# The last slot of the second mixture of experts: its transposes placed between two halves of the sums of the slot ahead

## The chip, the cores and the metric

The kernel runs on one core of one Trainium2 chip. The metric is the device time of one execution in microseconds (us); lower is better. The figure that counts is the median of several executions.

## What is computed

Three stages follow one another. The first is an attention of tokens and states in both directions; the second a mixture of experts in which every expert works on every row; the third, which this change touches, a routed mixture in which each row goes to one expert:

```python
def _moe2_ref(x, w_gate, w_output_gate, w1, w2):      # x is 2176 x 512, 8 experts, F = 1024
    logits = x @ w_gate
    e_idx = np.argmax(logits, axis=1)
    ...
    for e in range(E):
        mask = e_idx == e
        h = np.maximum(x[mask] @ w1[e], 0.0)
        ye = h @ w2[e]
        out[mask] = gate_w[mask, None] * eom[mask, e, None] * ye
```

All products are made in float32 quality from pairs of a high and a low part, as hi\*hi + hi\*lo + lo\*hi: three matmuls for each product.

## The kernel before, in words

The program has one hand-written stream of instructions for each engine, and the streams meet in semaphores alone. The third stage sorts the rows by expert into slots of 128 rows. A slot has one expert. How many slots there are is known only on the chip (here 20, numbers 0 to 19), so slots 0 to 2 are written out, the pairs of slots from 3 on stand in a loop with an `If` on a flag from memory (`pair_on`, lines 1074 to 1076 on TensorE), and the last slot, `end`, is written out behind the loop. The loop has room for 10 pairs; here 8 are on (slots 3 to 18), and two turns find their flag off.

For a slot `s` the work goes like this:

- GpSimd gathers its 128 rows; TensorE transposes them into PSUM bank 0 (`slot_transposes`, line 1014); ScalarE copies the high part (`high_xgT`, line 1388) and VectorE makes the low part (`low_xgT`, line 1821).
- `slot_hidden` (TensorE, lines 1020 to 1036): 24 matmuls with w1 into banks 1 and 2. Line 1022 forms the value of a wait, line 1025 is one of its waits, lines 1033 to 1035 are the matmuls.
- ScalarE takes the relu of banks 1 and 2 into `hs` (`relu_h`, line 1392).
- `slot_hidden_transposes` (TensorE, line 1043): 8 transposes of `hs` into banks 3 and 4.
- ScalarE writes the high part `hsTh` (`high_hsT`, line 1396), VectorE the low part `hsTl` (`low_hsT`, line 1827).
- `slot_output` (TensorE, lines 1047 to 1059): 24 matmuls with w2 into bank 5, in eight groups of three (lines 1056, 1057, 1058).
- VectorE scales the sum into `ys` (`scale_y`, line 1834), GpSimd scatters `ys` to the output (line 556).

In the loop TensorE works on two slots in turn: the hidden products of slot s, the row transposes of slot s + 1, the output sums of slot s - 1, the h transposes of slot s. So the ScalarE and VectorE steps on `hsT` of one slot run beside the hidden products of the next. `hsTh` and `hsTl` exist once.

Numbers that steer the code come from memory into registers: `load_of(s)` (line 1018) reads which of the loaded experts slot s uses, and line 1087 reads `last_slot`, from which `end` follows. These are instructions of TensorE's sequencer, which also issues the matmuls, in the order of the program. Behind the loop stands, on TensorE:

```python
            end = pe.value_load(last_slot[0:1, 0:1], min_val=0, max_val=SLOTS - 4) + 3
            slot_hidden(end, load_of(end))
            load = load_of(end - 1)
            slot_output(end - 1, load)
            load = load_of(end)
            slot_hidden_transposes(end)
            slot_output(end, load)
```

and on VectorE `scale_y(end - 1)`, `low_hsT(end)`, `scale_y(end)`, in this order. The expert weights are loaded by SyncE and split into high and low parts by ScalarE (line 1380) and VectorE (line 1817) inside the slots.

Of the kernel before, what the change touches and what calls it, by code (L numbers as in the profile page):

```python
# [4 lines left out]
F32 = mybir.dt.float32  # L5
F32R = mybir.dt.float32r
I32 = mybir.dt.int32
U32 = mybir.dt.uint32
ALU = mybir.AluOpType
ACT = mybir.ActivationFunctionType  # L10
# [3 lines left out]
def attention_then_two_moes(nc, x, state, w_gate, w1, w2, r_gate, r_out_gate, r_w1, r_w2, out, x2_rows):  # L14
# [3 lines left out]
    P = 128  # L18
    B, H, S, DH = x.shape
    NS = state.shape[2]  # L20
    D = H * DH
# [49 lines left out]
    with ctx:  # L71
# [8 lines left out]
        def place(name, shape, dt=F32, offset=None):  # L80
            size = 4
            for n in shape[1:]:
                size *= n
            if offset is None:
                offset = at[0]
                at[0] += (size + 31) // 32 * 32
                assert at[0] <= base + ARENA, name
            return nc.alloc_sbuf_tensor_at(name, shape, dt, offset=offset), offset
# [70 lines left out]
        def moe2(name, shape, dt=F32):  # L159
            t, o = place(name, shape, dt, m_at[0])  # L160
            size = 4
            for n in shape[1:]:
                size *= n
            m_at[0] = o + (size + 31) // 32 * 32
            assert m_at[0] <= m_at[1], name
            return t
# [3 lines left out]
        hs = moe2("hs", [P, F])  # L170
        hsTh = moe2("hsTh", [P, CF, P], F32R)
        hsTl = moe2("hsTl", [P, CF, P], F32R)
        xgTh = moe2("xgTh", [P, CD, P], F32R)
        xgTl = moe2("xgTl", [P, CD, P], F32R)
        ys = moe2("ys", [P, 2, D])
# [3 lines left out]
        pair_on = moe2("pair_on", [P, SLOTS // 2], I32)  # L179
        last_slot = moe2("last_slot", [P, 1], I32)  # L180
        load_tab = moe2("load_tab", [P, 2, E], I32)
        src_row = moe2("src_row", [P, SLOTS], U32)
        dst_row = moe2("dst_row", [P, SLOTS], U32)

# [416 lines left out]
        def _(pe):  # L601
# [415 lines left out]
            def load_of(s):  # L1017
                return pe.value_load(slot_load[0:1, s:s + 1] if isinstance(s, int) else slot_load[0:1, bass.ds(s, 1)],
                                     min_val=0, max_val=E - 1)

            def slot_hidden(s, load):
                pe.wait_ge(split1_lo, load * 4 + 4)
                pe.wait_ge(xgT_lo, s + 1)
                if not (isinstance(s, int) and s == 0):
                    pe.wait_ge(hs_ready, s)
                hi = pe.snap((load % 2) * (4 * WHALF))
                lo = pe.snap(hi + WHALF)
                for c in range(CD):
                    for half in range(2):
                        o = PS[:, 1 + half, :]  # L1030
                        w_hi = wsplit[:, bass.ds(hi + (c * F + half * BANK), BANK)]
                        w_lo = wsplit[:, bass.ds(lo + (c * F + half * BANK), BANK)]
                        mm(o, xgTh[:, c, :], w_hi, start=(c == 0), stop=False)  # L1033
                        mm(o, xgTh[:, c, :], w_lo, start=False, stop=False)  # L1034
                        last = mm(o, xgTl[:, c, :], w_hi, start=False, stop=(c == CD - 1))  # L1035
                last.then_inc(hs_done, 1)

            def slot_hidden_transposes(s):
                pe.wait_ge(hs_ready, s + 1)
                if not (isinstance(s, int) and s == 0):  # L1040
                    pe.wait_ge(hsT_lo, s)
                for c in range(CF):
                    last = tr(PS[:, 3 + c // 4, (c % 4) * P:(c % 4 + 1) * P], hs[:, c * P:(c + 1) * P], ident[:, :])  # L1043
                last.then_inc(hsT_done, 1)

            def slot_output(s, load):
                pe.wait_ge(split2_lo, load * 4 + 4)
                pe.wait_ge(hsT_lo, s + 1)
                if not (isinstance(s, int) and s < 1):
                    pe.wait_ge(ys_ready, s)  # L1050
                hi = pe.snap((load % 2) * (4 * WHALF) + 2 * WHALF)
                lo = pe.snap(hi + WHALF)
                for c in range(CF):
                    w_hi = wsplit[:, bass.ds(hi + c * D, D)]
                    w_lo = wsplit[:, bass.ds(lo + c * D, D)]
                    mm(PS[:, 5, :], hsTh[:, c, :], w_hi, start=(c == 0), stop=False)  # L1056
                    mm(PS[:, 5, :], hsTh[:, c, :], w_lo, start=False, stop=False)  # L1057
                    last = mm(PS[:, 5, :], hsTl[:, c, :], w_hi, start=False, stop=(c == CF - 1))  # L1058
                last.then_inc(slot_done, 1)

            slot_transposes(0, 0)
            pe.wait_ge(routed, 1)
# [4 lines left out]
            for s in (1, 2):  # L1067
                slot_hidden(s, load)
                load = load_of(s - 1)
                slot_transposes(s + 1, 1 - s % 2)  # L1070
                slot_output(s - 1, load)
                load = load_of(s + 1)
                slot_hidden_transposes(s)
            with pe.Fori(0, PAIRS_LOOPED) as k:
                on = pe.value_load(pair_on[0:1, bass.ds(k, 1)], min_val=0, max_val=1)
                with pe.If(on):
                    load = load_of(k * 2 + 3)
                    for par in (1, 0):
                        s = k * 2 + (4 - par)
                        slot_hidden(s, load)  # L1080
                        load = load_of(s - 1)
                        slot_transposes(s + 1, 1 - par)
                        slot_output(s - 1, load)
                        if par:
                            load = load_of(s + 1)
                        slot_hidden_transposes(s)
            end = pe.value_load(last_slot[0:1, 0:1], min_val=0, max_val=SLOTS - 4) + 3
            slot_hidden(end, load_of(end))
            load = load_of(end - 1)
            slot_output(end - 1, load)  # L1090
            load = load_of(end)
            slot_hidden_transposes(end)
            slot_output(end, load)


        @block.scalar
        def _(act):
# [293 lines left out]
                act.wait_ge(hs_done, s + 1)  # L1391
                A(hs[:, :].rearrange("p (u n) -> p u n", u=2), PS[:, 1:3, :], ACT.Relu).then_inc(hs_ready, 1)

            def high_hsT(s):
                act.wait_ge(hsT_done, s + 1)
                A(hsTh[:, :, :].rearrange("p (u v) n -> p u (v n)", u=2), PS[:, 3:5, :], ACT.Copy).then_inc(hsT_hi, 1)

            def next_load(s):

# [5 lines left out]
            def slot(s):  # L1405
                last, i, dst = next_load(s)
                with act.If(last):

                    high_split(dst, i, raw1_flat, raw1_loaded, split1_hi)
                relu_h(s)  # L1410
                high_xgT(s + 1)
                high_hsT(s)
                with act.If(last):

                    high_split(dst + 2 * WHALF, i, raw2_flat, raw2_loaded, split2_hi)
# [16 lines left out]
                        slot(k * 2 + (4 - par))  # L1432
            end = act.value_load(last_slot[0:1, 0:1], min_val=0, max_val=SLOTS - 4) + 3
            relu_h(end)
            high_hsT(end)


        @block.vector
        def _(dve):
# [381 lines left out]
                V.tensor_tensor(xgTl[:, :, :], PS[:, 0, :].rearrange("p (c m) -> p c m", c=CD), xgTh[:, :, :].bitcast(F32),  # L1821
                                ALU.subtract).then_inc(xgT_lo, 1)

            def low_hsT(s):
                dve.wait_ge(hsT_hi, s + 1)
                two = lambda v: v.rearrange("p (u v) n -> p u (v n)", u=2)
                V.tensor_tensor(two(hsTl[:, :, :]), PS[:, 3:5, :], two(hsTh[:, :, :].bitcast(F32)), ALU.subtract).then_inc(hsT_lo, 1)

            def scale_y(s, par):
                dve.wait_ge(slot_done, s + 1)  # L1830
                if not (isinstance(s, int) and s < 2):
                    dve.wait_ge(ys_stored[par], slot_dma_value(s, par) - 16)
                weight = slot_tab[:, 1, s:s + 1] if isinstance(s, int) else slot_tab[:, 1, bass.ds(s, 1)]
                V.tensor_scalar(ys[:, par, :], PS[:, 5, :], weight, None, ALU.mult).then_inc(ys_ready, 1)

            def slot(s, par):
                one = lambda v: v[0:1, s:s + 1] if isinstance(s, int) else v[0:1, bass.ds(s, 1)]
                last = dve.value_load(one(slot_last), min_val=0, max_val=1)
                i = dve.snap(dve.value_load(one(slot_load), min_val=0, max_val=E - 1) + 1)
                dst = dve.snap((i % 2) * (4 * WHALF))  # L1840
                with dve.If(last):
                    low_split(dst, i, raw1_flat, split1_hi, split1_lo)
                low_xgT(s + 1)
                if not (isinstance(s, int) and s == 0):
                    scale_y(s - 1, 1 - par)
                low_hsT(s)
                with dve.If(last):
                    low_split(dst + 2 * WHALF, i, raw2_flat, split2_hi, split2_lo)

# [23 lines left out]
            with dve.Fori(0, PAIRS_LOOPED) as k:  # L1873
                on = dve.value_load(pair_on[0:1, bass.ds(k, 1)], min_val=0, max_val=1)
                with dve.If(on):
                    for par in (1, 0):
                        slot(k * 2 + (4 - par), par)
            end = dve.value_load(last_slot[0:1, 0:1], min_val=0, max_val=SLOTS - 4) + 3
            scale_y(end - 1, 0)
            low_hsT(end)  # L1880
            scale_y(end, 1)


# [21 lines left out]
```

## Time and profile before

| | us |
|---|---|
| three executions | 1596.99, 1597.62, 1598.58 (median 1597.62) |
| the profiled execution, its own time | 1597.13 |
| its span, first to last instruction | 1595.4 |
| TensorE busy with matmuls | 1546.5 (97% of the span) |
| VectorE, ScalarE, GpSimd busy | 634.3, 516.2, 59.3 |
| mean granted TensorE clock | 0.985 of full speed |
| third stage's slots, first transposes to the end of the span | 1328 to 1595.4 |

The profiled execution took 0.49 us less than the median. A time in the trace counts from the span's start. PE is TensorE's matmul side, PEld its weight loads, PEldq and PEq its sequencer, DVE is VectorE, ACT ScalarE, POOL GpSimd. PEclk is the clock granted to TensorE as a share of its full 2.4 GHz, so 0.50 is 1.2 GHz. The start of a matmul is recorded, its end is modelled, so the distance from start to start is the measure of its cost.

### The profile page before, as it was taken

How to read it: one execution, taken by the hardware profiler on the slowest of the kernel's cores; microseconds unless marked ns; L12 is line 12 of the kernel's file. 1: busy time of each engine (PE TensorE's matmuls, PEld its weight loads, DVE VectorE, ACT ScalarE, POOL GpSimd, SP SyncE). 2: the span in 40 equal slices, each digit the busy share in tenths (PEclk: the TensorE clock that was granted, in tenths of full speed). 3: DMA queues.
4: the chain of work that ended last, by engine and by line, in shares of the span. 5: the costliest groups of instructions: out<-in, count | busy, mean ns of one | idle time of the engine just before them, and what ended most of it. 6: DMA issues, size and time to landing. Idle time of an engine off the chain costs nothing.

```text
span 1595.4 us, 20511 instructions
## 1 busy us (share of the span) xinstructions
PE 1546.5 (97%) x7280; PEld 1249.8 (78%) x7281; DVE 634.3 (40%) x1017; ACT 516.2 (32%) x875; POOL 59.3 (4%) x81
## 2 busy tenths in 40 slices
PE   5999999999999999999999999999999987999996
PEld 4878778778877887788778778877888876888885
DVE  6555663334233433433343335333432235545221
ACT  5533351233133323422342234123312231534211
POOL 2000000000000000000000000000000001111110
PEclk9999999999999999999999999999999987999998
DMA  8601252234033302431341134122301234534110
GB/s 257 180 14 33 75 183 61 80 92 133 14 106 93 112 21 92 126 87 32 101 132 54 53 106 126 34 79 88 92 27 27 92 132 137 171 122 140 39 46 11
DMA packets 97268, 143.57 MB, mean 90 GB/s; under 512 B 16608, under 2 KB 50400, under 8 KB 97184
## 3 DMA queue, kind: packets, MB, share of 16 engines
q1 hardware_dynamic: 92192, 128.55, 26.0%
q0 software_dynamic: 4160, 12.85, 2.7%
q8 instruction: 53, 0.87, 0.2%
q10 hardware_dynamic: 832, 1.05, 0.2%
q14 instruction: 31, 0.25, 0.0%
HBM read 98.88 MB, written 43.25 MB: 89 GB/s over the span
## 4 chain that ended last, share of the span: by engine, by line
PE 94%; DVE 2%; DMA 1%; ACT 1%; issue 1%; SPq 0%; ACTq 0%; POOL 0%; DVEq 0%; POOLq 0%
PE PS L883 15%; PE PS L884 14%; PE PS L885 14%; PE PS L869 7%; PE PS L871 7%; PE PS L870 7%; PE PS L656 3%; PE PS L1033 2%; PE PS L1056 2%; PE PS L1058 2%; PE PS L1035 2%; PE PS L1057 2%; PE PS L1034 2%; PE PS L1043 1%; PE PS L923 1%; PE PS L645 1%
## 5 line engine op out<-in xcount | busy, mean ns | idle before, releaser
L883 PE MATMUL PS<-w2h,hTh 128*128 128x512 f32 x1024 | 407.8, 398 | 0.0
L1532 DVE SCALAR_TENSOR_TENSOR hTl<-PS,hTh 128x512 fp32r<-128x512 f32 x256 | 176.9, 691 | 570.3 <-ACT hTh L1195 570.2
L884 PE MATMUL PS<-w2l,hTh 128*128 128x512 f32 x1024 | 399.2, 390 | 0.0
L885 PE MATMUL PS<-w2h,hTl 128*128 128x512 f32 x1024 | 398.9, 390 | 0.0
L1195 ACT ACTIVATE hTh<-PS 128x512 fp32r<-128x512 f32 x256 | 153.0, 598 | 670.4 <-PE PS L871 670.4
L883 PEld LDWEIGHTS PS<-w2h,hTh 128*128 128x128 f32 x1024 | 192.2, 188 | 58.5 <-DVE hTl L1532 18.9
L885 PEld LDWEIGHTS PS<-w2h,hTl 128*128 128x128 f32 x1024 | 192.2, 188 | 41.1
L884 PEld LDWEIGHTS PS<-w2l,hTh 128*128 128x128 f32 x1024 | 192.4, 188 | 37.2
L869 PE MATMUL PS<-aTh,swh 128*128 128x512 f32 x512 | 201.6, 394 | 6.5 <-DVE swl L1528 3.7
L871 PE MATMUL PS<-aTh,swl 128*128 128x512 f32 x512 | 199.9, 390 | 0.0
L870 PE MATMUL PS<-aTl,swh 128*128 128x512 f32 x512 | 199.8, 390 | 0.0
L869 PEld LDWEIGHTS PS<-aTh,swh 128*128 128x128 f32 x512 | 96.4, 188 | 27.2 <-DVE swl L1528 4.0
L871 PEld LDWEIGHTS PS<-aTh,swl 128*128 128x128 f32 x512 | 96.4, 188 | 20.3
L870 PEld LDWEIGHTS PS<-aTl,swh 128*128 128x128 f32 x512 | 96.5, 188 | 19.3
L1528 DVE TENSOR_TENSOR swl<-swraw,swh 128x512 fp32r<-128x512 f32 x128 | 87.2, 681 | 0.2 <-ACT swh L1179 0.2
L1511 DVE TENSOR_TENSOR w1l<-w1raw,w1h 128x512 fp32r<-128x512 f32 x70 | 48.1, 692 | 94.1 <-ACT w1h L1160 93.9
L1547 DVE SCALAR_TENSOR_TENSOR acc<-PS,prob,acc 128x512 f32<-128x512 f32 x119 | 81.9, 745 | 3.7 <-PE PS L885 3.4
L1179 ACT ACTIVATE swh<-swraw 128x512 fp32r<-128x512 f32 x128 | 79.8, 624 | 0.3 <-DMA swraw<-swout 0.3
L1190 ACT ACTIVATE swout<-PS 128x512 f32<-128x512 f32 x120 | 65.3, 596 | 42.9 <-PE PS L656 39.6
L1522 DVE TENSOR_TENSOR w2l<-w2raw,w2h 128x512 fp32r<-128x512 f32 x64 | 44.2, 691 | 75.0 <-ACT w2h L1170 74.8
L1170 ACT ACTIVATE w2h<-w2raw 128x512 fp32r<-128x512 f32 x64 | 40.4, 632 | 92.8 <-PE PS L885 92.8
L1033 PE MATMUL PS<-wsplit,xgTh 128*128 x160 | 64.7, 405 | 5.0 <-DVE xgTl L1821 2.9
(235 smaller groups left out, 1578.6 us busy)
## 6 DMA issues: line engine op xcount, KB each, us to landing
sw_rows<-swout SPq DMA_DIRECT2D x124, 256.0 KB, 2.4
swraw<-sw_rows SPq DMA_DIRECT2D x496, 64.0 KB, 2.4
raw<-in_moe_w SPq DMA_DIRECT2D x10, 2048.0 KB, 8.5
w1raw<-in_moe_w SPq DMA_DIRECT2D x70, 256.0 KB, 3.4
w2raw<-in_moe_w SPq DMA_DIRECT2D x64, 256.0 KB, 2.8
x_rows<-acc SPq DMA_DIRECT2D x16, 256.0 KB, 2.7
x_in<-in_x POOLq DMA_DIRECT2D x12, 256.0 KB, 5.2
sw_rows<-first_out SPq DMA_DIRECT2D x4, 256.0 KB, 3.7
```

The lines of the kernel that those rows point to most:

```text
L869: mm(o, swh[:, r, g, fs], aTh[:, g, cols], start=(g == 0), stop=False)
L870: mm(o, swh[:, r, g, fs], aTl[:, g, cols], start=False, stop=False)
L871: last = mm(o, swl[:, r, g, fs], aTh[:, g, cols], start=False, stop=(g == G - 1))
L883: mm(PS[:, 4 + j, :], hTh[:, i % 2, ts], w2h[:, fc, :], start=(fc == 0), stop=False)
L884: mm(PS[:, 4 + j, :], hTh[:, i % 2, ts], w2l[:, fc, :], start=False, stop=False)
L885: last = mm(PS[:, 4 + j, :], hTl[:, i % 2, ts], w2h[:, fc, :], start=False, stop=(fc == CF - 1))
L1033: mm(o, xgTh[:, c, :], w_hi, start=(c == 0), stop=False)
L1179: A(swh[:, q % SW_RING, :, :], swraw[:, q % SW_RING, :, :], ACT.Copy).then_inc(sw_hi, 1)
L1195: A(hTh[:, i % 2, :], PS[:, 0, :], ACT.Relu).then_inc(h_hi, 1)
L1528: V.tensor_tensor(swl[:, r, :, :], swraw[:, r, :, :], swh[:, r, :, :].bitcast(F32), ALU.subtract).then_inc(sw_lo, 1)
L1532: V.scalar_tensor_tensor(out=hTl[:, i % 2, :], in0=PS[:, 0, :], scalar=0.0, in1=hTh[:, i % 2, :].bitcast(F32), op0=ALU.max, op1=ALU.subtra ...
L1547: return V.scalar_tensor_tensor(out=acc[:, t, :], in0=PS[:, bank, :], scalar=weight, in1=acc[:, t, :], op0=ALU.mult, op1=ALU.add)
```

## The change

On TensorE the numbers for the end are read ahead of the loop. Behind the loop the 24 sums of slot `end - 1` are made in two halves of 12, with the h transposes of slot `end` between them. The last slot's `hsT` goes to buffers of its own (`end_hsTh` in the space of `x2T`, `end_hsTl` in the space of `xgTh` and `xgTl`), and its sums go to PSUM bank 6, without the wait for `ys_ready`. On VectorE `low_hsT(end)` moves ahead of `scale_y(end - 1)`.

```diff
+        end_hsTh, _ = place("end_hsTh", [P, CF, P], F32R, x2T_at)
+        end_hsTl, _ = place("end_hsTl", [P, CF, P], F32R, xgT_at)
...
+            def slot_sums(load, fcs, th, tl, bank):
+                hi = pe.snap((load % 2) * (4 * WHALF) + 2 * WHALF)
+                lo = pe.snap(hi + WHALF)
+                for c in fcs:
+                    w_hi = wsplit[:, bass.ds(hi + c * D, D)]
+                    w_lo = wsplit[:, bass.ds(lo + c * D, D)]
+                    mm(PS[:, bank, :], th[:, c, :], w_hi, start=(c == 0), stop=False)
+                    mm(PS[:, bank, :], th[:, c, :], w_lo, start=False, stop=False)
+                    last = mm(PS[:, bank, :], tl[:, c, :], w_hi, start=False, stop=(c == CF - 1))
+                return last
...
             def slot_output(s, load):
...
-                hi = pe.snap((load % 2) * (4 * WHALF) + 2 * WHALF)
...
-                last.then_inc(slot_done, 1)
+                slot_sums(load, range(CF), hsTh, hsTl, 5).then_inc(slot_done, 1)
...
+            end = pe.snap(pe.value_load(last_slot[0:1, 0:1], min_val=0, max_val=SLOTS - 4) + 3)
+            next_load, end_load = load_of(end - 1), load_of(end)
             with pe.Fori(0, PAIRS_LOOPED) as k:
...
-            end = pe.value_load(last_slot[0:1, 0:1], min_val=0, max_val=SLOTS - 4) + 3
-            slot_hidden(end, load_of(end))
-            load = load_of(end - 1)
-            slot_output(end - 1, load)
-            load = load_of(end)
+            slot_hidden(end, end_load)
+            pe.wait_ge(split2_lo, next_load * 4 + 4)
+            pe.wait_ge(hsT_lo, end)
+            pe.wait_ge(ys_ready, end - 1)
+            slot_sums(next_load, range(CF // 2), hsTh, hsTl, 5)
             slot_hidden_transposes(end)
-            slot_output(end, load)
+            slot_sums(next_load, range(CF // 2, CF), hsTh, hsTl, 5).then_inc(slot_done, 1)
+            pe.wait_ge(split2_lo, end_load * 4 + 4)
+            pe.wait_ge(hsT_lo, end + 1)
+            slot_sums(end_load, range(CF), end_hsTh, end_hsTl, 6).then_inc(slot_done, 1)
...
-            high_hsT(end)
+            high_hsT(end, end_hsTh)
...
-            scale_y(end - 1, 0)
-            low_hsT(end)
-            scale_y(end, 1)
+            low_hsT(end, end_hsTh, end_hsTl)
+            scale_y(end - 1, 0)
+            scale_y(end, 1, 6)
```

`high_hsT`, `low_hsT` and `scale_y` get the buffers and the bank as arguments; in the loop they are the old ones.

## Rows read from the trace of the kernel before

**Rows 1.** Busy time in stretches, PE alone: stretch, its length, PE busy, PEclk, DMA share, GB/s.

```profile
1363.00:1563.00 200.00, 198.63 (x973) 1.00 0.30 102
1562.80:1566.20 3.40, 1.74 (x11) 1.00 0.09 35
1576.40:1579.80 3.40, 0.84 (x8) 1.00 0.02 8
1579.80:1583.20 3.40, 3.37 (x8) 0.50 0.11 41
```

**Rows 2.** Waits of PE from 1363 to 1587: total us, times, longest.

```profile
PE PS L1056 <- DVE hsTl L1827: 2.6, 1, 2.6
PE PS L1033 <- issue: 1.8, 2, 1.7
PE PS L1033 <- DVE xgTl L1821: 1.2, 1, 1.2
```

**Rows 3.** Timeline at the loop's exit: start us, us, engine, line, operation [idle before].

```profile
1562.47 1.03 PE L1043 MATMUL PS<-ident,hs 128*128 128x128 f32 x8
...
1565.17 0.49 PE L1033 MATMUL PS<-wsplit,xgTh 128*128 x1 [1.67 <-issue]
...
1570.53 0.39 PE L1035 MATMUL PS<-wsplit,xgTl 128*128 x1
```

**Rows 4.** TensorE's sequencer by line, 1562.5 to 1565.4: ns min/median/max, first and last start.

```profile
L1087 PEldq TENSOR_LOAD <-last_slot x1: 312/312/312, 1563.3 to 1563.3; - x1
...
L1018 PEldq FUSED_REGOPS  x2: 51/98/146, 1563.9 to 1564.4; - x2
...
L1022 PEldq FUSED_REGOPS  x1: 47/47/47, 1564.7 to 1564.7; - x1
...
L1025 PEldq EVENT_SEMAPHORE  x1: 51/51/51, 1564.9 to 1564.9; - x1
```

**Rows 5.** Timeline of the tail, 1570 to 1590, columns as in rows 3.

```profile
1570.76 0.39 PE L1056 MATMUL PS<-wsplit,hsTh 128*128 x1
...
1570.96 1.03 ACT L1392 ACTIVATE hs<-PS 128x1024 f32<-128x1024 f32 x1 [6.39 <-PE PS L1035]
...
1576.20 1.04 PE L1043 MATMUL PS<-ident,hs 128*128 128x128 f32 x8
...
1577.28 1.02 ACT L1396 ACTIVATE hsTh<-PS 128x1024 fp32r<-128x1024 f32 x1 [5.29 <-PE PS L1043]
...
1578.34 1.22 DVE L1827 TENSOR_TENSOR hsTl<-PS,hsTh 128x1024 fp32r<-128x1024 f32 x1 [0.95 <-ACT hsTh L1396]
...
1579.83 0.79 PE L1056 MATMUL PS<-wsplit,hsTh 128*128 x1 [2.59 <-DVE hsTl L1827]
...
1586.76 0.39 PE L1058 MATMUL PS<-wsplit,hsTl 128*128 x1
1587.30 0.75 DVE L1834 TENSOR_SCALAR ys<-PS,slot_tab 128x512 f32<-128x512 f32 x1 [7.74 <-PE PS L1058]
1588.85 0.98 POOL L556 DMA_INDIRECT out<-ys,dst_row  x1 [9.67 <-DVE ys L1834]
```

**Rows 6.** Timeline inside the loop: 8 transposes and the second matmul behind them.

```profile
1550.22 1.03 PE L1043 MATMUL PS<-ident,hs 128*128 128x128 f32 x8
...
1551.32 0.40 PE L1034 MATMUL PS<-wsplit,xgTh 128*128 x1
```

**Rows 7.** TensorE's sequencer at the loop's entry, columns as in rows 4.

```profile
L1074 PEldq MOVE  x1: 37/37/37, 1362.2 to 1362.2; - x1
...
L1025 PEldq EVENT_SEMAPHORE  x1: 51/51/51, 1364.2 to 1364.2; - x1
```

**Rows 8.** Timeline at the loop's entry: slot 3's first matmul.

```profile
1365.27 0.48 PE L1033 MATMUL PS<-wsplit,xgTh 128*128 x1
```

**Rows 9.** Instruction queue, 1563 to 1575 (packets, MB, share of 16 engines); the loop's jumps.

```profile
q8 instruction: 1, 0.02, 0.7%
...
L1074 PEldq COMPARE_BRANCH  x10: 76/211/237, 1387.8 to 1563.1; - x10
```

More of the change, by code:

```diff
@@ L172, in attention_then_two_moes @@
         hsTl = moe2("hsTl", [P, CF, P], F32R)
+        xgT_at = m_at[0]
         xgTh = moe2("xgTh", [P, CD, P], F32R)
@@ L1050, in slot_output @@
                     pe.wait_ge(ys_ready, s)
-                hi = pe.snap((load % 2) * (4 * WHALF) + 2 * WHALF)
[L1052 to L1058, printed above, removed]
-                last.then_inc(slot_done, 1)
+                slot_sums(load, range(CF), hsTh, hsTl, 5).then_inc(slot_done, 1)
             slot_transposes(0, 0)
@@ L1392, in relu_h, with high_hsT @@
                 A(hs[:, :].rearrange("p (u n) -> p u n", u=2), PS[:, 1:3, :], ACT.Relu).then_inc(hs_ready, 1)
-            def high_hsT(s):
+            def high_hsT(s, th):
                 act.wait_ge(hsT_done, s + 1)
-                A(hsTh[:, :, :].rearrange("p (u v) n -> p u (v n)", u=2), PS[:, 3:5, :], ACT.Copy).then_inc(hsT_hi, 1)
+                A(th[:, :, :].rearrange("p (u v) n -> p u (v n)", u=2), PS[:, 3:5, :], ACT.Copy).then_inc(hsT_hi, 1)
             def next_load(s):
@@ L1411, in slot @@
                 high_xgT(s + 1)
-                high_hsT(s)
+                high_hsT(s, hsTh)
                 with act.If(last):
@@ L1822, in low_xgT, with low_hsT, scale_y @@
                                 ALU.subtract).then_inc(xgT_lo, 1)
-            def low_hsT(s):
+            def low_hsT(s, th, tl):
                 dve.wait_ge(hsT_hi, s + 1)
                 two = lambda v: v.rearrange("p (u v) n -> p u (v n)", u=2)
-                V.tensor_tensor(two(hsTl[:, :, :]), PS[:, 3:5, :], two(hsTh[:, :, :].bitcast(F32)), ALU.subtract).then_inc(hsT_lo, 1)
-            def scale_y(s, par):
+                V.tensor_tensor(two(tl[:, :, :]), PS[:, 3:5, :], two(th[:, :, :].bitcast(F32)), ALU.subtract).then_inc(hsT_lo, 1)
+            def scale_y(s, par, bank=5):
                 dve.wait_ge(slot_done, s + 1)
@@ L1833, in scale_y @@
                 weight = slot_tab[:, 1, s:s + 1] if isinstance(s, int) else slot_tab[:, 1, bass.ds(s, 1)]
-                V.tensor_scalar(ys[:, par, :], PS[:, 5, :], weight, None, ALU.mult).then_inc(ys_ready, 1)
+                V.tensor_scalar(ys[:, par, :], PS[:, bank, :], weight, None, ALU.mult).then_inc(ys_ready, 1)
             def slot(s, par):
@@ L1845, in slot @@
                     scale_y(s - 1, 1 - par)
-                low_hsT(s)
+                low_hsT(s, hsTh, hsTl)
                 with dve.If(last):
```

## The prediction

> **What bounds the kernel now.** I read the busy time by stretches first. From the loop's entry to its exit TensorE is busy 198.63 of 200 us at the full clock [rows 1], so what delays TensorE by some time in the loop delays the end by the same time, and what shortens its work behind the loop ends the kernel earlier. The waits of PE come second: from the entry to the last sums there are three places where it waits [rows 2]. The 1.2 us on `xgTl` inside the loop hang on ScalarE and VectorE splits that start behind a transposed h of the slot before, that is on TensorE's own progress; I expect them to move along with it. The other two lie in the end: 1.67 us at the loop's exit, where nothing but the sequencer is late [rows 3], and 2.59 us before the last 24 sums, for `hsTl` [rows 5]. Third I read the timeline and the sequencer's instructions around both. In the tail the reader is to see one chain: transposes at 1576.20, `hsTh` at 1577.28, `hsTl` from 1578.34 to 1579.56, first sum at 1579.83, so 3.63 us from transposes to sums with nothing on TensorE but the 8 transposes [rows 5]. And the clock, granted in full up to there, is 0.50 in the next 3.4 us, just after a stretch in which PE was busy 0.84 us of 3.40 [rows 1]. The 0.50 is the 1.2 GHz level.
>
> **Part 1: transposes between the halves.** The 24 sums of slot 18 (`end - 1`) run from 1570.76 to 1576.20 [rows 5], 0.227 us each. With 12 of them moved behind the transposes, these start 12 x 0.227 = 2.72 us earlier. Their input is ready: the relu of `end` runs from 1570.96 to 1571.99 [rows 5], the transposes would start at 1573.48, 1.5 us later. The other 12 sums then cover the conversion. From the start of the transposes the second matmul behind them comes at 1.10 us [rows 6], ten more at 0.227 and one more step end the half at 1.10 + 11 x 0.227 = 3.60 us. The chain to the last sums takes 3.63 us, as above. The two meet, and I put the remaining idle at nothing (up to 0.1 us is in the range). So the last 24 sums start 2.72 us earlier.
>
> The buffers make this possible. Without `end_hsTh` and `end_hsTl` ScalarE would overwrite what the second half reads. They cost nothing: same instructions, same sizes. The wait for `ys_ready` that bank 6 saves is not late now (`ys` of slot 18 is not what PE waits for [rows 2]), but in the new order `scale_y(end - 1)` comes behind the second half and would hold the last sums; the bank avoids that.
>
> **Part 2: the clock.** Before, the last 24 sums take from 1579.83 to 1586.76 + 0.39 = 1587.15, 7.32 us, a part of them at 0.50. The 24 hidden products at the exit also start from standstill, at the full clock, and take from 1565.17 to 1570.53 + 0.39 = 1570.92, 5.75 us [rows 3]. If PE has no long pause before the last sums the clock has no cause to fall; gain 1.57 us. The three executions of before spread over 1.6 us, so it may be that not all of them pay this; the price lies between 0 and 1.57, and I take the profiled one.
>
> **Part 3: numbers loaded early, the exit.** From the read of `last_slot` at 1563.3 over `load_of(end)` at 1563.9 to line 1022 at 1564.7 the sequencer spends 1.4 us, and from its wait at 1564.9 it is about 0.3 us to the matmul at 1565.17 [rows 3, 4]. The transposes ahead end in the meantime, so all of the 1.4 us is idle PE. It goes. What stays, some 0.3 us, is the loop's last jump. The two later reads in the tail are covered by queued matmuls before and cost nothing.
>
> **Part 4: numbers loaded early, the entry.** The reads are not gone: three stand ahead of the loop now, `last_slot` (0.65 us), `load_of(end - 1)` and `load_of(end)` (0.8 us each by the same rows), with one or two register steps for the snap, 0.1 us: 2.35 us [rows 4]. Does something hide them? The sequencer reaches the loop's first instruction at 1362.2 and slot 3's wait at 1364.2; 0.3 us later, at 1364.5, it could start the matmul that PE begins at 1365.27 [rows 7, 8]. The cover is 0.75 us. So 2.35 - 0.75 = 1.6 us become idle PE at the entry, and by the busy loop they reach the end. Bounds: 0 if the sequencer's lead were larger than it looks, 2.35 if nothing were covered. I take 1.6, since both lead and reads are rows. PE's pause there, like that of 1.67 us at the exit with the same 8 transposes ahead, is one at which the clock stayed at 1.00 [rows 1].
>
> A rule speaks to this. The Trainium skill (Advanced Engine Details and Errata, Engine Queue Depths) gives TensorE a queue of 64 instructions. By that rule the sequencer could stand several us ahead of the array, the reads at the entry would be covered, and the sum would be 5.7 instead of 4.1 us. The trace does not show such a lead here.
>
> **Part 5: VectorE and GpSimd.** VectorE makes `low_hsT(end)` first; `scale_y(end - 1)` then finds the second half just done and takes 0.75 us while PE is in the last sums. Its scatter (1 us of GpSimd) starts about 0.8 us behind it, some 4 us before the last `ys`; it hides. If it did not, 1 us is at stake. From the last sum to the end, 1587.15 to 1595.4, nothing changes: 8.25 us. The extra waits of TensorE in the tail (`split2_lo`, `hsT_lo`) are long satisfied, except the last, which is the chain of part 1.
>
> **Sum.** 2.72 + 1.57 + 1.4 = 5.7 us gained, 1.6 lost: 4.1 us. The profiled execution of before took 1597.13 us (span 1595.4), so its counterpart comes to 1593.0; that execution was 0.49 under the median, so against the median of 1597.62 I say 1593.5 us. A measurement of this kernel tells about 0.2% (3.2 us) from no change; 4.1 us is 0.26%.
>
> **Rivals.**
> A, the reads at the entry are hidden. For it: the queue is deep by name. Against it: the two times of rows 7 and 8. Time: 1597.62 - 5.7 = 1591.9. Chance 0.12.
> B, the clock gives less: either the median execution of before does not pay the 1.57 us, or the new pause at the entry makes the clock fall there and the loss comes back. For it: the spread of the three executions, and that a pause of 2.59 us was enough once. Against it: the exit's pause of 1.67 us did not do it. Time: 1597.62 - 2.5 = 1595.1. Chance 0.25.
> C, the overlap does not happen: the last sums still wait about as long, for instance because PE's second half runs late behind the transposes or VectorE is held. Then only the moved reads act, 1.4 - 1.6, and the time is 1597.8. Against it: every input of parts 1 and 5 has over 1 us in hand. Chance 0.05.
> D, slower. The reads and register steps ahead of the loop shift its body in the instruction memory. Before, the loop's jumps take 0.24 us at most, and no instruction packet of queue q8 falls in 1376 to 1563; the one behind the exit keeps an engine for 0.7% of 16 x 12 us, 1.3 us [rows 9]. If the shifted body no longer stayed resident, each of the 8 turns would fetch at the jump and again in the body, 2 x 1.3 us less the 0.75 us of cover: 8 x 1.85 = 15 us, and 1597.6 - 4.1 + 15 = 1608.5. It decides the sign from 0.5 us per turn on. Against it: a shift of some twenty instructions in a body of over 300. Chance 0.03.
> The Trainium skill (Runtime: NRT & Kernel Launch, Instruction fetch mechanics) says that a jump whose target is not in the window held has to wait for a DMA fetch. By it such a shift could cost at each turn; the ten jumps of the trace agree with a body that is held, and no run here shows the other case.
>
> **How the numbers follow.** The forecast has 0.55. Its own range is 1592.5 to 1594.5 (0.3 us on the reads, 0.1 on the meeting point, 0.5 on the median of few runs). With A on the lower side and B on the upper one the range is 1591.6 to 1595.6; outside it are C, D and the far edges, under 2 in 10. Faster by over 0.2% means under 1594.4: most of the forecast's share (0.50), all of A (0.12), a little of B (0.05), 0.67. Slower: D and chance errors, 0.04. The rest is 0.29.
>
> **What would show it.** In the new trace: (1) PE waits for the sequencer before slot 3's first matmul by 1.3 to 1.9 us, where there was nothing; wrong if it is under 0.3 (A). (2) At the exit the wait "issue" of 1.67 us is about 0.3. (3) In the tail 12 sums, 8 transposes, 12 sums, with `hsTh` and `hsTl` inside the second half, and a wait of PE for `hsTl` of under 0.2 us instead of 2.6. (4) PEclk 1.00 up to the last sum, and the last 24 sums in 5.7 to 5.9 us. (5) Jumps of the loop at 0.2 us each. A clock of 0.50 anywhere between 1363 and the last sum, or a PE wait over 0.5 us in the tail, would make the prediction wrong in that term.

## The result, and the profile after

The changed kernel's median is 1593.01 us over 9 executions (1591.82 to 1595.9), that of before, now also over 9, is 1598.07 us (1596.99 to 1599.03). The ratio is 0.9972 with a 95% interval of 0.9963 to 0.9981: faster by 3.0 to 5.9 us. In two later series of 11 executions each, each beside the kernel before on its chip, the same program gave 0.9978 (0.9969 to 0.9987) and 0.998 (0.9971 to 0.9989). All three intervals hold the forecast gain of 4.1 us (0.26%); the later two ratios lie a little under it, the first a little over. The medians of the later two series are 1594.54 and 1595.06 us.

The profiled execution took 1592.22 us, its span is 1590.5 us, 4.9 less than before. The waits of PE from 1361 to 1587 (us in total, times, longest) are to be read against [rows 2]. The wait for `hsTl` is gone, the one for `xgTl` is unchanged, and the sequencer's longest wait is shorter and elsewhere:

```profile
PE PS L1037 <- issue: 1.4, 2, 1.1
PE PS L1037 <- DVE xgTl L1835: 1.2, 1, 1.2
```

Lines after the change are 4 higher on TensorE: L1037 is the first hidden product, L1047 the h transposes, and L1056 to L1058 are now `slot_sums`. Its timeline shows three places, the loop's entry, its exit and the tail (start us, us, engine, line, operation, idle before it); they answer to [rows 8], [rows 3] and [rows 5].

```profile
1363.91 1.03 PE L1047 MATMUL PS<-ident,hs 128*128 128x128 f32 x8
1366.08 0.49 PE L1037 MATMUL PS<-wsplit,xgTh 128*128 x1 [1.14 <-issue]
...
1563.26 1.03 PE L1047 MATMUL PS<-ident,hs 128*128 128x128 f32 x8
...
1564.52 0.49 PE L1037 MATMUL PS<-wsplit,xgTh 128*128 x1 [0.22 <-issue]
...
1570.08 0.39 PE L1056 MATMUL PS<-wsplit,hsTh 128*128 x1
1570.28 1.03 ACT L1406 ACTIVATE hs<-PS 128x1024 f32<-128x1024 f32 x1 [4.92 <-PE PS L1039]
...
1572.81 1.04 PE L1047 MATMUL PS<-ident,hs 128*128 128x128 f32 x8
1573.60 0.47 PE L1056 MATMUL PS<-wsplit,hsTh 128*128 x1
1573.88 1.02 ACT L1410 ACTIVATE end_hsTh<-PS 128x1024 fp32r<-128x1024 f32 x1 [2.57 <-PE PS L1047]
...
1574.94 1.22 DVE L1841 TENSOR_TENSOR end_hsTl<-PS,end_hsTh 128x1024 fp32r<-128x1024 f32 x1 [8.32 <-ACT end_hsTh L1410]
...
1576.22 0.39 PE L1058 MATMUL PS<-wsplit,hsTl 128*128 x1
1576.45 0.46 PE L1056 MATMUL PS<-wsplit,end_hsTh 128*128 x1
...
1576.88 0.75 DVE L1848 TENSOR_SCALAR ys<-PS,slot_tab 128x512 f32<-128x512 f32 x1 [0.71 <-PE PS L1058]
...
1578.43 0.98 POOL L560 DMA_INDIRECT out<-ys,dst_row  x1 [12.28 <-DVE ys L1848]
...
1581.84 0.40 PE L1058 MATMUL PS<-wsplit,end_hsTl 128*128 x1
1582.39 0.75 DVE L1848 TENSOR_SCALAR ys<-PS,slot_tab 128x512 f32<-128x512 f32 x1 [4.76 <-PE PS L1058]
1583.94 0.98 POOL L560 DMA_INDIRECT out<-ys,dst_row  x1 [4.53 <-DVE ys L1848]
```

The reader is to see the second half of the sums (1573.60 to 1576.22) with ScalarE's and VectorE's steps inside it, and the first matmul on `end_hsTh` at 1576.45, one matmul step (0.23 us) behind the last one of the second half. The busy time of two stretches (stretch, length, PE busy, PEclk, DMA share, GB/s), to be read against [rows 1]: the clock is full where PE begins the last sums and stays so, and the entry, with PE busy 2.26 of 3.40 us, did not make it fall.

```profile
1363.00:1366.40 3.40, 2.26 (x14) 1.00 0.00 0
...
1574.00:1577.40 3.40, 3.40 (x16) 1.00 0.00 0
1577.40:1580.80 3.40, 3.40 (x16) 1.00 0.13 49
```

Where the 4.9 us went, by differences of starts in the two timelines:

| stretch | before | after | difference |
|---|---|---|---|
| to slot 2's h transposes (not touched by the change) | 1364.48 | 1363.91 | -0.57 |
| slot 2's h transposes to slot 3's first matmul | 0.79 | 2.17 | +1.38 |
| slots 3 to 18 up to the loop's last transposes | 197.20 | 197.18 | -0.02 |
| those transposes to the first hidden product of `end` | 2.70 | 1.26 | -1.44 |
| from there to the last h transposes | 11.03 | 8.29 | -2.74 |
| those to the first of the last sums | 3.63 | 3.64 | +0.01 |
| last 24 sums | 7.32 | 5.79 | -1.53 |
| end of the sums to the end of the span | 8.25 | 8.26 | +0.01 |

Without the first row the change brings 4.33 us.

### The profile page after: what moved, and what is told of

Read it like the earlier page. It is cut to its first block, busy times and chain, and to the rows that moved or that the text cites. A ratio compares the mean times of both kernels' runs of the same rounds, so it can differ in the third digit from the quotient of the medians.

```text
span 1590.5 us, 20507 instructions
## 1 busy us (share of the span) xinstructions
PE 1544.3 (97%) x7280; PEld 1247.6 (78%) x7281; DVE 634.6 (40%) x1017; ACT 516.3 (32%) x875; POOL 59.3 (4%) x81
## 4 chain that ended last, share of the span: by engine, by line
PE 94%; DVE 2%; DMA 1%; issue 1%; ACT 1%; SPq 0%; ACTq 0%; POOL 0%; DVEq 0%; POOLq 0%
PE PS L887 15%; PE PS L888 14%; PE PS L889 14%; PE PS L873 7%; PE PS L875 7%; PE PS L874 7%; PE PS L660 3%; PE PS L1037 2%; PE PS L1039 2%; PE PS L1038 2%; PE PS L1058 2%; PE PS L1056 2%; PE PS L1057 2%; PE PS L1047 1%; PE PS L649 1%; PE PS L902 1%
## 5 line engine op out<-in xcount | busy, mean ns | idle before, releaser
L1037 PE MATMUL PS<-wsplit,xgTh 128*128 x160 | 65.2, 408 | 4.7 <-DVE xgTl L1835 2.9
```

## The experiments

The level of a whole execution differs by more than the terms in question: before ran from 1595.68 to 1602.49 us in one series of 30. So each experiment is also read from its trace, over the stretch from slot 1's first hidden product to the last matmul, which leaves out what happens ahead of it:

| kernel | stretch, us | per slot |
|---|---|---|
| before | 246.02 | 12.25 |
| reads alone | 245.96 | 12.25 |
| before, filled wait | 244.34 | 12.25 |
| halves alone | 242.68 | 12.29 |
| whole change: first trace / two more | 241.72 / 242.31, 242.28 | 12.25 / 12.29 |
| reads beside slot 0, three traces | 240.76, 240.78, 240.33 | 12.25 |
| same, one bank | 241.81 | 12.25 |
| same, old order on VectorE | 243.35 | 12.25 |
| same, five and three | 240.92 | 12.25 |
| last_slot alone ahead of the loop | 241.05 | 12.25 |

"Per slot" is the distance of the same matmul in two neighbouring slots in which nothing waits. It comes at two values, 12.25 and 12.29, for the same program too; over some 17 slots the higher one makes 0.6 to 0.7 us, which has to be taken off before rows are compared.

### Reads alone

```diff
 (kernel before)
+            end = pe.snap(pe.value_load(last_slot[0:1, 0:1], min_val=0, max_val=SLOTS - 4) + 3)
+            next_load, end_load = load_of(end - 1), load_of(end)
             with pe.Fori(0, PAIRS_LOOPED) as k:
...
-            end = pe.value_load(last_slot[0:1, 0:1], min_val=0, max_val=SLOTS - 4) + 3
-            slot_hidden(end, load_of(end))
-            load = load_of(end - 1)
-            slot_output(end - 1, load)
-            load = load_of(end)
+            slot_hidden(end, end_load)
+            slot_output(end - 1, next_load)
             slot_hidden_transposes(end)
-            slot_output(end, load)
+            slot_output(end, end_load)
```

> Only the reads of last_slot and of the two load numbers move ahead of the loop; the tail keeps its old order. Theory (the sequencer's lead at the loop's entry covers 0.75 us of some 2.2 us of reads): PE idles about 1.4 us more ahead of slot 3's first matmul and about 1.4 us less behind the loop, the 2.6 us wait for hsTl and the clock of 0.50 in the last sums stay, and the time is that of the kernel before within 0.2 us. Rival (the reads are covered at the entry): 1.4 us faster than before, no new idle at slot 3.

Measured: median 1598.26 us over 11 executions against 1598.12, ratio 1.0 (0.9991 to 1.0009). The timeline at the entry, and the tail:

```profile
1366.58 1.03 PE L1043 MATMUL PS<-ident,hs 128*128 128x128 f32 x8
1368.79 0.49 PE L1033 MATMUL PS<-wsplit,xgTh 128*128 x1 [1.18 <-issue]
...
1578.21 1.04 PE L1043 MATMUL PS<-ident,hs 128*128 128x128 f32 x8
...
1581.77 0.49 PE L1056 MATMUL PS<-wsplit,hsTh 128*128 x1 [2.52 <-DVE hsTl L1826]
...
1588.76 0.40 PE L1058 MATMUL PS<-wsplit,hsTl 128*128 x1
```

The early reads only move the idle time from the exit to the entry. The theory stands, the rival (covered at the entry) falls. The tail is that of before, with the clock's fall in it: 1581.77 to 1589.16 is 7.39 us for the last sums. Busy time in a stretch of them:

```profile
1583.30:1586.70 3.40, 3.40 (x10) 0.50 0.00 0
```

### Halves alone

```diff
 (whole change)
-            end = pe.snap(pe.value_load(last_slot[0:1, 0:1], min_val=0, max_val=SLOTS - 4) + 3)
-            next_load, end_load = load_of(end - 1), load_of(end)
             with pe.Fori(0, PAIRS_LOOPED) as k:
...
-            slot_hidden(end, end_load)
+            end = pe.value_load(last_slot[0:1, 0:1], min_val=0, max_val=SLOTS - 4) + 3
+            slot_hidden(end, load_of(end))
+            next_load = load_of(end - 1)
...
+            end_load = load_of(end)
             pe.wait_ge(split2_lo, end_load * 4 + 4)
```

> Only the tail is changed: halves, own buffers, bank 6, new order on VectorE; the numbers are read behind the loop as before. Theory: last sums 2.7 us earlier and 1.5 us shorter by the full clock, so 4.3 us faster than before, the same as the whole change. Rival (the early reads carry a part of the gain): 2.7 to 3.0 us faster, 1.4 us slower than the whole change.

Measured: median 1593.21 us over 5, ratio 0.9965 (0.9952 to 0.9979). The wait at the exit is that of before, and the last sums follow the transposes without a wait that the view lists:

```profile
1568.24 0.49 PE L1037 MATMUL PS<-wsplit,xgTh 128*128 x1 [1.67 <-issue]
...
1576.56 1.03 PE L1047 MATMUL PS<-ident,hs 128*128 128x128 f32 x8
...
1580.22 0.50 PE L1056 MATMUL PS<-wsplit,end_hsTh 128*128 x1
```

The stretch is 242.68 at the slower step, and the whole change in its traces at the same step takes 242.31 and 242.28. So the halves alone bring nearly all; the whole change is 0.4 us better in the stretch, where I had said "the same" and the rival 1.4. Of the 0.4, 0.3 is a shorter wait before slot 5 (0.35 against 0.65 us from the start of the last transpose to the matmul behind it), whose cause the next experiment shows. The median of the whole change beside it was higher, 1594.54 us: with 5 and 11 executions and this spread the medians do not order two kernels that are so near.

### Reads beside slot 0

```diff
 (whole change)
             slot_hidden(0, load_of(0))
+            end = pe.snap(pe.value_load(last_slot[0:1, 0:1], min_val=0, max_val=SLOTS - 4) + 3)
+            next_load, end_load = load_of(end - 1), load_of(end)
             slot_transposes(1, 1)
...
-            end = pe.snap(pe.value_load(last_slot[0:1, 0:1], min_val=0, max_val=SLOTS - 4) + 3)
-            next_load, end_load = load_of(end - 1), load_of(end)
             with pe.Fori(0, PAIRS_LOOPED) as k:
```

It ran three times, twice with the whole change beside it.

> The whole change, with the three reads placed behind slot 0's hidden products, where matmuls are queued for 5 us and more. Theory: the idle of 1.4 us at slot 3 goes, the exit stays short, so 5.7 us faster than before and 1.4 us faster than the whole change. Rival (the reads cost the same wherever they stand, because the sequencer has no spare time anywhere): the time of the whole change.

> The changed kernel as it is, again, as the measure for the three beside it: 4.3 us faster than before by the trace. Its executions so far fell into two groups, at a mean granted clock of 0.988 or 0.987 and of 0.985. Theory: the longer ones have a stretch at 0.50 more, in which TensorE works at half speed; a trace of one shows where. If the pause at slot 3 makes the clock fall, that stretch begins near 1365 us, and the kernel with the reads beside slot 0 has no such group. Rival: the stretch lies elsewhere (at the stage's start near 1334 us) and every kernel here can have it.

> The whole change with the three reads beside slot 0, again, for a narrower interval and a second trace. Theory: no idle at slot 3, and 5.3 to 5.7 us faster than before; from the start of slot 1's hidden products to the last sum's start 240.6 us against 241.7 of the whole change and 246.0 of before (in traces with 12.25 us per slot). The pause between slots 4 and 5 is 0.4 us longer than in the whole change, since a weight load that lands at its own time is no longer covered by the pause at slot 3. Rival: that pause was chance and is 0.3 us here.

> The changed kernel once more, beside the version with the reads at slot 0, on one chip: 4.3 us faster than before by the trace's terms, pause at slot 3 of 1.1 us, pause before slot 5 of 0.3 to 0.4 us.

> Reads beside slot 0, beside the whole change on one chip. Theory: 1.0 us (0.6 to 1.4) faster than the whole change in the median, no pause at slot 3, pause before slot 5 of 0.4 to 0.9 us by when the weights land. Rival (no gain, the pause at slot 3 is paid back by shorter waits later): the two medians within 0.3 us and the stretch from slot 1 to the last sum alike.

Measured: medians 1592.96 (5 executions), 1593.2 (8) and 1592.75 (7), ratios 0.9964 (0.9951 to 0.9978), 0.9969 (0.9959 to 0.998) and 0.9966 (0.9955 to 0.9978). The whole change beside the first and the third: 1594.54 (0.9978) and 1595.06 (0.998). The ratio is lower in both pairs, by 0.0014, some 2 us. The intervals of the ratios still overlap, but all 12 executions of the two series lie under the median of the whole change on their chip, so which is the faster is not in doubt. How much is less sure: the medians differ by 1.58 and 2.31 us, the second more than the 0.6 to 1.4 that I expected, and the stretches, which leave out what happens ahead of slot 1, say 0.9 to 1.4 us (240.3 to 240.8 against 241.7, at 12.25 each). The entry is back to 0.79 us from transposes to matmul, as [rows 8] against 1364.48 of before. From the third trace:

```profile
1363.85 1.03 PE L1047 MATMUL PS<-ident,hs 128*128 128x128 f32 x8
1364.64 0.48 PE L1037 MATMUL PS<-wsplit,xgTh 128*128 x1
...
1563.09 0.49 PE L1037 MATMUL PS<-wsplit,xgTh 128*128 x1 [0.27 <-issue]
```

That the gain is not always the full 1.4 us has its place before slot 5. There the step from the last transpose's start to the next matmul's, 0.03 where nothing waits, is 0.34 to 0.38 us in all four traces with a pause at slot 3, and 0.38 to 0.90 us in the ten without one (in six of them at most 0.44). The timeline of the second trace of this kernel:

```profile
1392.63 0.49 PE L1037 MATMUL PS<-wsplit,xgTh 128*128 x1 [0.63 <-issue]
```

and the waits of ScalarE in the same trace (1375 to 1392) name what is late, a load of expert weights:

```profile
ACT wsplit L1394 <- DMA raw<-in_moe_w: 0.6, 1, 0.6
```

In the whole change's first trace ScalarE has no such wait. The load is issued when VectorE has split the weights before it (1374.31 there, 1374.88 before), 10.40 us behind the start of slot 2's transposes in both, and these lie ahead of the pause. So the load does not move with the pause, and a pause at slot 3 gives it time: up to 0.5 us of the 1.4 is paid back before slot 5. The traces agree among themselves: without ScalarE's wait for the load the step is 0.34 to 0.39 us, with a wait of 0.18, 0.43, 0.50, 0.52 and 0.60 us it is 0.44, 0.65, 0.81, 0.83 and 0.90.

The view names `issue`, that is TensorE's sequencer, and not the load, and its rows show the link (same trace: ScalarE's relu of slot 4, then the loop's jump):

```profile
1389.01 1.01 ACT L1406 ACTIVATE hs<-PS 128x1024 f32<-128x1024 f32 x1
...
L1083 PEldq COMPARE_BRANCH  x1: 227/227/227, 1390.2 to 1390.2; - x1
```

ScalarE makes the relu behind its splits of the weights, TensorE's sequencer waits for the relu ahead of slot 4's transposes, and only then come the jump and the two reads of the next turn, some 2.5 us up to the matmul at 1392.63. It is the same want of cover as at the loop's entry. How late the load lands differs from execution to execution (in the third trace, without a pause, the step was 0.38). Of the three traces two, at 0.81 and 0.90, have the longer step that I expected.

The expectation on the two groups of executions: the whole change's execution of 1596.66 us had its clock at 0.50 for 34.1 us from 1304.4 on, the one of 1592.22 for 27.3 us from 1307.4 on, ahead of slot 1 in both (busy time by stretches, first of the longer, then of the shorter execution):

```profile
1304.40:1338.50 34.10, 19.25 (x77) 0.50 0.40 138
...
```

```profile
1307.40:1334.70 27.30, 14.06 (x52) 0.50 0.33 109
...
```

Slot 1's first hidden product starts at 1343.95 and at 1340.12. With 0.6 us for the slower step, these 3.8 us are all of the 4.4 by which the spans differ. No trace has the clock at 0.50 near slot 3. The spread comes from ahead of the change, and kernels without the pause have it too.

### The kernel before, with the wait filled

```diff
 (kernel before)
             slot_hidden_transposes(end)
+            fill = pe.snap((load % 2) * (4 * WHALF))
+            for c in range(12):
+                mm(PS[:, 7, :], xgTh[:, c % CD, :], wsplit[:, bass.ds(fill + c * BANK, BANK)], start=True, stop=True)
             slot_output(end, load)
```

> The kernel before, with 12 extra matmuls between the last transposes and the last sums; they read xgTh and the split weights and write PSUM bank 7, whose contents nobody uses. The wait for hsTl stays 3.6 us from the transposes to the first of the last sums, but TensorE is busy in it. Theory (the last sums were slow because the clock had fallen after the wait): the clock stays at 1.00 and the last 24 sums take 5.8 us instead of 7.3, so 1.5 us faster than before. Rival (they are slow for another reason, such as a cold start behind the wait on new data): 7.3 us again, time as before.

Measured: median 1597.7 us over 10 against 1598.53 over 30, ratio 0.9992 (0.9981 to 1.0002), which alone does not tell 1.5 us from nothing. The trace does: transposes at 1578.76, fill from 1579.55, first of the last sums at 1582.40, last at 1587.64, so 3.64 us between them against 3.63 in [rows 5], and 5.24 + 0.39 = 5.63 us for the last sums in place of 7.32. Timeline, then busy time by stretches:

```profile
1578.76 1.04 PE L1043 MATMUL PS<-ident,hs 128*128 128x128 f32 x8
1579.55 3.01 PE L1095 MATMUL PS<-wsplit,xgTh 128*128 x12
1582.40 0.42 PE L1056 MATMUL PS<-wsplit,hsTh 128*128 x1
```

```profile
1578.80:1582.20 3.40, 3.40 (x21) 1.00 0.00 0
1582.40:1585.80 3.40, 3.40 (x16) 1.00 0.09 35
```

The stretch of the table is 1.68 us shorter than before. What made the last sums slow was the clock, and what made it fall was that TensorE stood still.

### One bank, and the old order on VectorE

```diff
 (reads beside slot 0)
             pe.wait_ge(hsT_lo, end + 1)
-            slot_sums(end_load, range(CF), end_hsTh, end_hsTl, 6).then_inc(slot_done, 1)
+            pe.wait_ge(ys_ready, end)
+            slot_sums(end_load, range(CF), end_hsTh, end_hsTl, 5).then_inc(slot_done, 1)
...
-            scale_y(end, 1, 6)
+            scale_y(end, 1)
```

> Halves with the reads beside slot 0, but the last sums stay in bank 5 and wait for scale_y of the slot ahead. Theory: scale_y starts 0.4 us behind the second half's end and takes 0.75 us, so PE waits about 1.3 us before the last sums and the time is 1.2 to 1.4 us over that with bank 6. The clock stays at 1.00, for the pause is short. Rival (the last sums wait for hsTl anyway, or the first matmuls can be queued meanwhile): no difference, bank 6 is for nothing.

```diff
 (reads beside slot 0)
-            low_hsT(end, end_hsTh, end_hsTl)
             scale_y(end - 1, 0)
+            low_hsT(end, end_hsTh, end_hsTl)
```

> Halves with the reads beside slot 0 and bank 6, but VectorE keeps its old order: scale_y of the slot ahead, then low_hsT. Theory: scale_y waits for the second half, so low_hsT starts 0.75 us behind that and the last sums come 0.3 + 0.75 + 1.2 + 0.3 us, about 2.4 us, later than in the new order; if the clock falls on this pause another 1.5 us are lost, by the pause of 2.6 us of the kernel before it may. Rival: low_hsT was late anyway, difference under 0.5 us.

Measured: one bank 1594.98 us over 10, ratio 0.9982 (0.9971 to 0.9993); old order 1594.77 over 10, ratio 0.9984 (0.9974 to 0.9993), both above the 0.9969 of the kernel beside them. The intervals overlap, and the medians put the two in the other order than their waits do, so the traces decide. The timelines, one bank first:

```profile
1578.14 0.75 DVE L1849 TENSOR_SCALAR ys<-PS,slot_tab 128x512 f32<-128x512 f32 x1 [0.71 <-PE PS L1058]
1579.14 0.50 PE L1056 MATMUL PS<-wsplit,end_hsTh 128*128 x1 [1.26 <-DVE ys L1849]
```

```profile
1576.18 0.75 DVE L1848 TENSOR_SCALAR ys<-PS,slot_tab 128x512 f32<-128x512 f32 x1 [10.33 <-PE PS L1058]
1576.85 1.22 DVE L1841 TENSOR_TENSOR end_hsTl<-PS,end_hsTh 128x1024 fp32r<-128x1024 f32 x1
...
1578.32 0.49 PE L1056 MATMUL PS<-wsplit,end_hsTh 128*128 x1 [2.40 <-DVE end_hsTl L1841]
```

and a stretch of the last sums with the old order:

```profile
1578.30:1581.70 3.40, 3.38 (x15) 1.00 0.13 49
```

The bank keeps away 1.26 us, the order 2.40 us: both expectations on the wait hold, and both parts are needed. By the stretches of the table, each against a trace with nearly the same pause before slot 5, the bank is worth 1.48 us and the order 2.59 us; the medians say 1.8 and 1.6. The clock stayed at 1.00 in both; the pause of 2.40 us has matmuls right ahead of it, those of 2.59 and 2.52 us after which it fell have the 8 transposes there.

### Five and three, and one read

```diff
 (reads beside slot 0)
-            slot_sums(next_load, range(CF // 2), hsTh, hsTl, 5)
+            slot_sums(next_load, range(5), hsTh, hsTl, 5)
             slot_hidden_transposes(end)
-            slot_sums(next_load, range(CF // 2, CF), hsTh, hsTl, 5).then_inc(slot_done, 1)
+            slot_sums(next_load, range(5, CF), hsTh, hsTl, 5).then_inc(slot_done, 1)
```

> Reads beside slot 0; the transposes stand behind 15 sums and ahead of 9 instead of 12 and 12. Theory (12 sums just cover the 3.6 us of transposes and conversion): the transposes start 0.68 us later, the 9 sums end 2.9 us behind their start, PE waits 0.6 to 0.7 us for hsTl and the last sums start 0.7 us later than with halves. Rival (the conversion has slack, 9 sums cover it too): no wait.

```diff
 (whole change)
             end = pe.snap(pe.value_load(last_slot[0:1, 0:1], min_val=0, max_val=SLOTS - 4) + 3)
-            next_load, end_load = load_of(end - 1), load_of(end)
             with pe.Fori(0, PAIRS_LOOPED) as k:
...
-            slot_hidden(end, end_load)
+            slot_hidden(end, load_of(end))
+            next_load = load_of(end - 1)
...
+            end_load = load_of(end)
             pe.wait_ge(split2_lo, end_load * 4 + 4)
```

> Only last_slot is read ahead of the loop, the two load numbers behind it. Theory (the sequencer has 0.75 us in hand at the entry and a read of last_slot takes 0.65): no pause or under 0.15 us ahead of slot 3's first matmul, and behind the loop PE idles 1.0 us (0.8 less than the 1.67 of before, which had two reads, is 0.2 with none). Rival (any read there costs its full length): a pause of 0.6 us at slot 3.

One execution each (1593.89 and 1593.02 us), so the traces decide. Timeline of PE with five and three:

```profile
1574.51 1.04 PE L1047 MATMUL PS<-ident,hs 128*128 128x128 f32 x8
1578.11 0.49 PE L1056 MATMUL PS<-wsplit,end_hsTh 128*128 x1 [0.48 <-DVE end_hsTl L1841]
```

With one read, at the entry and at the exit:

```profile
1365.33 1.03 PE L1047 MATMUL PS<-ident,hs 128*128 128x128 f32 x8
1366.12 0.48 PE L1037 MATMUL PS<-wsplit,xgTh 128*128 x1
...
1565.25 0.49 PE L1037 MATMUL PS<-wsplit,xgTh 128*128 x1 [0.97 <-issue]
```

Nine sums do not cover the conversion: a wait of 0.48 us, less than the 0.6 to 0.7 that I said. Twelve just do. That a split with more behind the transposes could bring no more, since PE is busy throughout, is argued and not run. One read of `last_slot` is free at the entry: 0.79 us from transposes to matmul, as without any, and 0.97 us of idle at the exit, where I expected 1.0.

## Why the prediction was right

The sum held because its terms did, by the first trace against that of before:

- Transposes between the halves: said 2.72, measured 2.74. The meeting point was put at no idle time, with 3.60 us of work against 3.63 us of chain; the last sums came 3.64 us behind the transposes with no wait that the view lists, and the experiment with nine sums shows how thin the cover is.
- The clock: said 1.57, measured 1.53, and 1.68 by the filled wait, the one experiment that keeps the order of before; by an estimate some 0.1 us of the 1.68 is not the clock but the first matmul step, which took 0.33 us behind the wait at the exit of before and 0.25 us here. The doubt that not every execution of before pays it got no support: the second trace with the old tail pays it as well. Two traces do not show that all do.
- The reads at the exit: said 1.4, measured 1.44.
- The reads at the entry: said 1.6 lost, measured 1.38. The step that was off is the length of the reads. I took 2.35 us; the sequencer's instructions in the changed kernel have them from 1361.66 to 1363.81, 2.16 us (0.65 and twice 0.75), with no step of its own for the snap. As sign (1) I named an idle time of 1.3 to 1.9 us, and the view lists 1.14: it counts from the modelled end of the transposes, while start to start gives 1.38. First read and first instruction of the loop, in the view of the sequencer by line (columns as in [rows 4]):

```profile
L1081 PEldq TENSOR_LOAD <-last_slot x1: 310/310/310, 1361.7 to 1361.7; - x1
...
L1083 PEldq MOVE  x1: 37/37/37, 1363.8 to 1363.8; - x1
```

  The cover of 0.75 us was right: 2.16 - 0.75 = 1.41, and one read of 0.65 us fits under it. Up to 0.5 us of the pause is paid back before slot 5, which I had not seen. I counted three waits in [rows 2], which has two under `issue`; the second, 0.17 us, is the one before slot 5, and it is tied to a weight load that does not move along with TensorE. In sum the two moves of the reads cancel (reads alone: ratio 1.0).
- VectorE and GpSimd: nothing, as said. The scatter of slot 18 starts at 1578.43, 5.5 us ahead of the last.

Of the rivals, A (reads hidden at the entry) fell with the pause of 1.14 us. The rule of the Trainium skill on the queue of 64 instructions (Advanced Engine Details and Errata, Engine Queue Depths), by which A would hold, gives no such lead here: three reads of 2.16 us stopped the array. B (the clock gives less) fell for the trace. C fell with the waits. D (the body leaves the instruction memory) fell: the loop keeps its 12.25 us per slot, and its jumps take 76, 211 and 227 ns (shortest, median, longest). The first median lies 5.06 us under that of before and not 4.1; 0.57 us of the span came from ahead of the change, and the later series, at 0.9978 and 0.998 or 3.5 and 3.2 us, show that the rest is chance of few executions. So it is in part luck that the first median, 1593.01 us, lies so near the 1593.5 of the forecast. The medians of the later series, 1594.54 and 1595.06 us, lie inside the wide range but above the forecast's own of 1592.5 to 1594.5; the kernel before was at 1598.1 us beside them, 0.5 over the 1597.62 that the forecast starts from.

The version that beats both kernels is the one with the reads beside slot 0, 0.9966 against 0.998 in the last series.

## What to carry to other kernels

At the end of a pipeline the last item has nobody behind it to hide its conversions; split the sums of the item ahead and put the last item's transposes between the halves, with as many sums behind them as the conversion lasts, and give the last item its own buffers, its own bank and the first place in VectorE's order. Moving scalar reads out of the end is worth nothing if they go where the sequencer has no time in hand: compare the time of its first instruction there with that of the array, and put them where matmuls are queued. A pause of TensorE costs its own length and, if the clock falls, more than half of that again in the work behind it (here 2.59 and 1.5 us).

## What was not expected

- Two pauses of nearly one length differed in the clock: 2.52 and 2.59 us behind 8 transposes and it fell to 0.50, 2.40 us behind matmuls and it did not. In the trace of the reads alone it fell 1.5 us after PE had resumed, at 1583.3. The runs do not tell the length of the pause from what stood ahead of it.
- The same program runs its slots at 12.25 or at 12.29 us from one execution to the next, at a granted clock of 1.00 in both. The cause stays open.
- The stretch at 0.50 ahead of the slots lasts 27.3, 30.7 or 34.1 us in the 14 traces and carries most of the spread of whole executions, up to 4 us, about as much as the change is worth.
